# Opening of a fused convolution and two-MLP kernel: softmax in three parts, weights in column parts, other queue orders

**Profiler page.** One profiled execution on the slowest core, in us unless ns is written; L12 is line 12 of the kernel. 1 busy time (PEld: TensorE's weight loads), 2 busy tenths in 40 slices (PEclk: granted clock), 3 DMA queues, 4 the chain that ended last, 5 costly groups with the idle time before them and its releaser, 6 DMA issues.

```text
span 1535.7 us, 20409 instructions
## 1 busy us (share of the span) xinstructions
PE 1388.0 (90%) x7040; PEld 1230.3 (80%) x7040; DVE 1184.2 (77%) x1469; ACT 1056.4 (69%) x1363; POOL 390.9 (25%) x258
## 2 busy tenths in 40 slices
PE   0147899999999999999999999999999999999999
PEld 0136788898988889898888989898888989888888
DVE  7469896887878788786978788797868879697851
ACT  1157686767778676777867677776867677786741
POOL 4280605124060502305060411406050230600000
PEclk9989999999999999999999999999999999999999
DMA  6320000101010000101010010101001010000000
GB/s 175 132 80 1 29 1 1 39 1 39 0 39 0 18 21 0 39 0 39 0 39 0 0 39 0 39 0 39 0 0 39 0 39 0 11 0 11 1 11 11
DMA packets 12924, 35.77 MB, mean 23 GB/s; under 512 B 1636, under 2 KB 7522, under 8 KB 12384
## 3 DMA queue, kind: packets, MB, share of 16 engines
q1 hardware_dynamic: 12896, 35.40, 7.5%
...
## 4 chain that ended last, share of the span: by engine, by line
PE 64%; DVE 15%; issue 8%; ACT 8%; DMA 2%; POOL 1%; SPq 0%; ACTq 0%; DVEq 0%; POOLq 0%
PE dn L623 26%; DVE num L572 3%; DVE den L567 3%; PE hid L614 3%; PE hid L618 3%; PE hid L616 3%; PE hid L617 3%; PE hid L615 3%; PE val L614 3%; ACT seed L448 2%; PE val L615 2%; PE val L618 2%; PE val L616 2%; PE val L617 2%; PE gat L614 2%
## 5 line engine op out<-in xcount | busy, mean ns | idle before, releaser
L623 PE MATMUL dn<-dn_w,num 128*128 128x192 f32 x2048 | 389.1, 335 | 10.0 <-DVE num L578 10.0
L623 PEld LDWEIGHTS dn<-dn_w,num 128*128 128x128 f32 x2048 | 357.0, 196 | 29.5 <-DVE num L578 7.1
L435 ACT ACTIVATE den<-hid,coef 128x512 f32<-128x512 f32 x256 | 175.0, 684 | 195.8 <-PE hid L618 187.2
L623 PE MATMUL dn<-dn_w,glu 128*128 128x192 f32 x1536 | 280.3, 326 | 0.0
L623 PEld LDWEIGHTS dn<-dn_w,glu 128*128 128x128 f32 x1536 | 256.4, 189 | 11.6 <-issue 0.2
L395 POOL TENSOR_SCALAR rms<-rms 128x4 f32<-128x4 f32 x16 | 3.1, 193 | 1028.5 <-ACT square L460 1028.5
L556 DVE TENSOR_TENSOR num<-num,hid 128x512 f32<-128x512 f32 x256 | 175.3, 685 | 110.4 <-ACT num L437 109.3
L603 DVE TENSOR_TENSOR glu<-glu,val 128x512 f32<-128x512 f32 x192 | 131.7, 686 | 161.5 <-PE val L618 90.9
L614 PE MATMUL hid<-x_ah,up_ah 128*128 128x512 f32 x256 | 125.6, 491 | 85.6 <-DVE num L559 84.1
L437 ACT ACTIVATE num<-hid,coef 128x512 f32<-128x512 f32 x256 | 198.6, 776 | 0.0
L559 DVE SCALAR_TENSOR_TENSOR num<-num,coef,hid 128x512 f32<-128x512 f32 x256 | 190.4, 744 | 0.0
...
## 6 DMA issues: line engine op xcount, KB each, us to landing
...
```

The costliest lines, as they stand in the source:

```text
L435: act.activation(chunk(den, c % 8), h, ACT.Abs, scale=B_RAW[:, 1:2])
L623: done = pe.matmul(banks[:, j // 2, j % 2 * D:(j % 2 + 1) * D], acts[:, j * P:(j + 1) * P], w, start=first and j % 2 == 0, stop=last, skip ...
```

**Old kernel.**

| | us |
|---|---|
| median of three runs | 1536.58 (1536.55 to 1537.99) |
| the profiled execution | 1537.52 |
| its span, first to last instruction | 1535.7 |
| busy in it: TensorE, VectorE, ScalarE, GpSimd | 1388.0, 1184.2, 1056.4, 390.9 |
| granted TensorE clock, mean share of full speed | 0.982 |

**Reference program.**

```python
# x: [2, 4096, 192], weight_gen: [2, 4096, 8 heads, 7 taps]
w = softmax(weight_gen, over the 7 taps)
out[b, s, h, :] = sum_k w[b, s, h, k] * x_padded[b, s + k, h, :]     # 6 zero rows ahead of each sequence
h = out @ w_in                                                       # 192 -> 2048
P = a0 + a1 h + a2 h^2 + a3 h^3;   Q = 1 + |b0||h| + |b1| h^2
y = (P / (Q + 1e-6)) @ w_out                                         # 2048 -> 192
xn = y / sqrt(mean(y^2) + 1e-6) * rms_g
out = (silu(xn @ w_gate) * (xn @ w_val)) @ w2_out                    # 192 -> 1536 -> 192
```

**Change tried.** The softmax runs in three parts: block 0, blocks 1 and 2, blocks 3 to 15. The first two lie in `glu`, the third in `stage`, peaks and totals in space of their own. Logits of the first two parts and the small loads are issued by ScalarE; SP begins with the rows of block 0. The w_in pieces are cut by columns into a first part of 512 (pieces 0, 1; remainders by VectorE, counter `wlo0`) and the rest (2, 3); they are staged in the upper half of `num`. w_gate and w_val are pieces 4 to 7. ScalarE copies pieces 0 to 5 ahead of `x_high`; GpSimd takes no piece before `conv0_ready` and the normalised second part, then 2 to 5; pieces 6 and 7 are in the lists of iteration 0, now behind `linear` 7 and `linear` 9, and on GpSimd both ahead of the taps of block 1. `up1` 4 of block 0 waits for the pieces 2 and 3. Logits of part three are loaded after all splits; its maximum (VectorE, ahead of `horner` 0), subtraction (GpSimd, end of its list) and exp (ScalarE, ahead of `linear` 5) are in iteration 1, sum and reciprocal (VectorE, behind `horner` 8) in iteration 1 too, the product (GpSimd, end of its list) in iteration 2; SP writes them before `load(1)`. The coefficients -a and |b| are made after the second part's product. The waits of `linear` for the writes fall away; `silu` 0 has one. The diff, shortened:

```diff
 ACT_PROGRAM = program("""
...
+silu 6 2, abs 5 1, linear 13 1, root 2 1, square 4 1, linear 14 1, linear 15 1, silu 7 2, square 5 1,
+abs 6 1, x_high 0 0, abs 7 1, silu 8 2, x_high 1 0, root 3 1, square 6 1, silu 9 2, square 7 1, linear 0 0,
+linear 1 0, linear 2 0, silu 10 2, ss 0 1, linear 3 0, abs 0 0, silu 11 2, linear 4 0, xn_high 0 1,
+xn_high 1 1, abs 1 0, softmax 0 1, linear 5 0, silu 0 1, y 0 2, root 0 0, silu 1 1, linear 6 0, silu 2 1,
+linear 7 0, piece 6 0, square 0 0, abs 2 0, silu 3 1, square 1 0, abs 3 0, silu 4 1, root 1 0, linear 8 0,
+linear 9 0, piece 7 0, square 2 0, silu 5 1, square 3 0, linear 10 0, linear 11 0, abs 4 0, linear 12 0,
...
 DVE_PROGRAM = program("""
...
+softmax 0 1, horner 0 0, horner 1 0, glu 9 2, horner 2 0, glu 10 2, xn 0 1, glu 11 2, horner 3 0, xn_low 0 1,
...
+qy 0 0, py 1 0, newton 0 0, qy 1 0, glu 4 1, newton 1 0, horner 8 0, softmax 1 1, horner 9 0, py 2 0, qy 2 0,
+horner 10 0, glu 5 1, newton 2 0, horner 11 0, horner 12 0, qy 3 0, py 3 0, glu 6 1, horner 13 0, newton 3 0,
...
 POOL_PROGRAM = program("""
-piece 2 0, rms 0 2, piece 3 0, mul 0 0, piece 4 0, mul 1 0, piece 5 0, mul 2 0, add 1 0, mul 3 0, add 2 0,
-mul 4 0, add 3 0, mul 5 0, add 4 0, mul 6 0, add 5 0, add 6 0,
+piece 6 0, rms 0 2, piece 7 0, mul 0 0, mul 1 0, mul 2 0, add 1 0, mul 3 0, add 2 0, mul 4 0, add 3 0,
+mul 5 0, add 4 0, mul 6 0, add 5 0, add 6 0, softmax 1 2, softmax 0 1,
...
+ONCE = ("piece", "softmax")
...
+    PARTS = ((0, 1), (1, 3), (3, NBLK))
+    MOST = NBLK - 3
...
+        EARLY = 4 * P
...
-            ([w_in[0:DA, :]], num[:, 0:F1], up1_ah[:, :], up1_al[:, :]),
-            ([w_in[DA:D, :]] * 2, num[:, F1:2 * F1], up1_bh[:, :], up1_bl[:, :]),
+            ([w_in[0:DA, 0:EARLY]], up1_a[:, 0:EARLY], up1_ah[:, 0:EARLY], up1_al[:, 0:EARLY]),
+            ([w_in[DA:D, 0:EARLY]] * 2, up1_b[:, 0:EARLY], up1_bh[:, 0:EARLY], up1_bl[:, 0:EARLY]),
+            ([w_in[0:DA, EARLY:F1]], up1_a[:, EARLY:F1], up1_ah[:, EARLY:F1], up1_al[:, EARLY:F1]),
+            ([w_in[DA:D, EARLY:F1]] * 2, up1_b[:, EARLY:F1], up1_bh[:, EARLY:F1], up1_bl[:, EARLY:F1]),
...
-        FIRST = 2
+        BY_DVE = 2
+        LOWS = len(PIECES) - BY_DVE
...
-        NORM_COLS = ((0, 2 * SLOTS * HK), (2 * SLOTS * HK, 2 * T), (2 * T, PER * HK))
-        LOGIT_COLS = ((0, 2 * SLOTS * HK), (2 * SLOTS * HK, PER * HK))
-        peaks, totals = flat_stage[:, 0:PER * H], flat_stage[:, PER * H:2 * PER * H]
-
         def logits_of(part):
-            lo, hi = LOGIT_COLS[part]
-            return den[:, lo:hi].rearrange("p (a k) -> p a k", k=K), (hi - lo) // K
+
+            lo, hi = PARTS[part]
+            here = (flat_glu, flat_glu[:, SLOTS * HK:], flat_stage)[part]
+            return here[:, 0:(hi - lo) * SLOTS * HK]
...
+        def normalise(eng, part):
+            logits, _, total = groups_of(part)
+            eng.wait_ge(sm_inverse, part + 1)
+            eng.tensor_tensor(logits, logits, total.unsqueeze(2).broadcast_to(list(logits.shape)),
+                              ALU.mult).then_inc(sm_norm, 1)
...
-            def logits_in(part):
-                cols = slice(*LOGIT_COLS[part])
-                sp.dma_start(den[:, cols], w_rows[:, cols]).then_inc(wgen_in[part], 16)
-            logits_in(0)
-            sp.dma_start(A_RAW, a.partition_broadcast(P)).then_inc(small_in, 16)
-            sp.dma_start(B_RAW, b.partition_broadcast(P)).then_inc(small_in, 16)
-            g_col = rms_g.rearrange("(d o) -> d o", o=1)
-            sp.dma_start(G_A, g_col[0:DA, :]).then_inc(small_in, 16)
-            for half in range(2):
-                sp.dma_start(coef[half * DB:(half + 1) * DB, 13:14], g_col[DA:D, :]).then_inc(small_in, 16)
-
...
-                if n >= FIRST + 2:
-                    sp.wait_ge(wlo, n - 1)
+                if n >= BY_DVE + 4:
+                    sp.wait_ge(wlo, n - BY_DVE - 1)
...
+                sp.dma_start(x_in[:, miss:XW], x_rows[:, 0:XW - miss]).then_inc(xw_in, 16)
                 sp.wait_ge(halo0, blk + 1)
-                sp.dma_start(x_in[:, miss:XW], x_rows[:, 0:XW - miss]).then_inc(xw_in, 16)
                 for q in range(0, P, SEQ_P):
                     sp.dma_start(x_in[q + 1:q + SEQ_P, 0:miss],
                                  x_rows[q:q + SEQ_P - 1, PER * D - miss:PER * D]).then_inc(xw_in, 16)
...
             def norm_out(part):
-                cols = slice(*NORM_COLS[part])
-                sp.dma_start(w_norm[:, cols], den[:, cols]).then_inc(wnorm_out[part], 16)
+                lo, hi = PARTS[part]
+                sp.wait_ge(sm_norm, part + 1)
+                sp.dma_start(w_norm[:, lo * SLOTS * HK:hi * SLOTS * HK], logits_of(part)).then_inc(wnorm_out, 16)
 
             load_first(0)
-            load_piece(0)
-            load_piece(1)
-            logits_in(1)
+            for n in range(4):
+                load_piece(n)
+            load_piece(4)
+            load_piece(5)
             src, dst = DOWN[0]
             sp.dma_start(dst[:, :, :], src).then_inc(down_in[0], 16)
-            sp.wait_ge(smax, 6)
-            norm_out(0)
             sp.wait_ge(conv0_ready, 1)
             load_first(1)
-            sp.wait_ge(wnorm_out[0], 16)
+            norm_out(1)
+            sp.wait_ge(wnorm_out, 16)
             sp.dma_start(w_blk[:, :], w_norm[:, SLOTS * HK:2 * SLOTS * HK]).then_inc(xw_in, 16)
-            sp.wait_ge(smax, 12)
-            norm_out(1)
-            norm_out(2)
-            for n in range(FIRST, len(PIECES)):
-                load_piece(n)
+            load_piece(6)
+            load_piece(7)
             src, dst = DOWN[1]
             sp.dma_start(dst[:, :, :], src).then_inc(down_in[1], 16)
-            for part in (1, 2):
-                sp.wait_ge(wnorm_out[part], 16)
+            sp.wait_ge(wlo, LOWS)
+            lo, hi = PARTS[2]
+            sp.dma_start(logits_of(2), w_rows[:, lo * SLOTS * HK:hi * SLOTS * HK]).then_inc(wgen_in[2], 16)
...
             load(0)
+            norm_out(2)
+            sp.wait_ge(wnorm_out, 32)
             load(1)
...
-            piece_low(0, 0)
-            less_peak(pool, 1)
-            piece_low(0, 1)
+            def softmax_of_rest(_, step):
+                (less_peak, normalise)[step](pool, 2)
+
             pool.wait_ge(conv0_ready, 1)
             pool.memset(x_in[:, 0:(HALO - SLOTS) * D], 0.0).then_inc(halo0, 1)
+            pool.wait_ge(sm_norm, 2)
+            for n in range(BY_DVE, 6):
+                piece_low(0, n)
...
+            for part in range(2):
+                lo, hi = PARTS[part]
+                act.dma_start(logits_of(part), w_rows[:, lo * SLOTS * HK:hi * SLOTS * HK]).then_inc(wgen_in[part], 16)
+            act.dma_start(A_RAW, a.partition_broadcast(P)).then_inc(small_in, 16)
+            act.dma_start(B_RAW, b.partition_broadcast(P)).then_inc(small_in, 16)
+            g_col = rms_g.rearrange("(d o) -> d o", o=1)
+            act.dma_start(G_A, g_col[0:DA, :]).then_inc(small_in, 16)
+            for half in range(2):
+                act.dma_start(coef[half * DB:(half + 1) * DB, 13:14], g_col[DA:D, :]).then_inc(small_in, 16)
...
             def exponentials(part):
-                act.wait_ge(smax, part * 6 + 2)
-                part_logits = den[:, slice(*LOGIT_COLS[part])]
-                act.activation(part_logits, part_logits, ACT.Exp).then_inc(sexp, 1)
+                act.wait_ge(sm_less, part + 1)
+                act.activation(logits_of(part), logits_of(part), ACT.Exp).then_inc(sm_exp, 1)
+
+            def softmax_of_rest(_, step):
+                exponentials(2)
...
             exponentials(0)
-            piece_high(0, 0)
-            piece_high(0, 1)
+            exponentials(1)
+            for n in range(6):
+                piece_high(0, n)
             x_high(0, 0)
             x_high(0, 1)
-            exponentials(1)
             act.wait_ge(coefs, 2)
-            act.wait_ge(smax, 12)
-            act.wait_ge(wlo, FIRST)
...
+                if isinstance(blk, int) and (blk, m) == (0, 0):
+                    act.wait_ge(wnorm_out, 16)
...
-            def softmax(part):
-                logits, groups = logits_of(part)
-                peak, total = peaks[:, 0:groups], totals[:, 0:groups]
...
+            def softmax_inverse(part):
+                logits, guarded, total = groups_of(part)
+                dve.wait_ge(sm_exp, part + 1)
+                dve.tensor_reduce(total, logits, axis=AX_X, op=ALU.add).then_inc(sm_total, 1)
+                dve.wait_ge(sm_total, part + 1)
+                dve.tensor_scalar(guarded, total, 1e-9, None, ALU.add).then_inc(sm_guard, 1)
+                dve.wait_ge(sm_guard, part + 1)
+                dve.reciprocal(total, guarded).then_inc(sm_inverse, 1)
+
+            def softmax_of_rest(_, step):
+                (softmax_peak, softmax_inverse)[step](2)
+
+            def piece_low(n):
+                dve.wait_ge(whi, n + 1)
```

(34 more changed lines are left out.)

73 lines of the change are left out of this document (33 added, 40 removed).

**Estimate beforehand.** The opening was the bound: TensorE stood 36.0 us for horner 0 because ScalarE's linear 0 waited behind weight pieces and softmax. Terms -49.7 + 13.1 + 13.8 = -22.8 us gave 1514 us, eight in ten between 1500 and 1526.

**After the run.**

| | before | after |
|---|---|---|
| median of four runs, us | 1537.28 (1536.55 to 1538.12) | 1518.05 (1516.39 to 1520.11) |
| profiled execution, span | 1537.52, 1535.7 | 1517.92, 1516.1 |
| busy: TensorE, VectorE, ScalarE, GpSimd | 1388.0, 1184.2, 1056.4, 390.9 | 1395.3, 1185.2, 1058.5, 396.0 |
| granted TensorE clock | 0.982 | 0.972 |

The account below looks back on a forecast made before the run.

Parts of the forecast that it names:

- (f): Iteration 1, VectorE away ten us: TensorE runs ahead by what its rings hold, -2 us; granted clock may fall, +1.
- Opening: Start of the kernel to linear 0 of block 0: it starts at 33.7 instead of 83.44, gain 49.7 us (44 to 53).
- Block 0: Linear 0 to root 3: late splits push block 1's taps among VectorE's products, loss 13.1 us (5 to 16.4).
- Third softmax part: Moved from the opening into iterations 1 and 2, loss 13.8 us (6 to 22).
- (a): VectorE's softmax_peak(2) before horner 0 of block 1, which follows newton without a gap: +3.2 us.
- (b): GpSimd's less_peak, 5.9 us, holds rms of block 0 until just before xn needs it: free, margin 0.5 us.
- (c): ScalarE's exp and table load before linear 5: +3.5 us; VectorE's later products no longer meet taps: -2.1 us.
- (d): VectorE's softmax_inverse(2) (reduce, sum, reciprocal) after horner 8, in a stretch without VectorE gaps: +6.3 us.
- (e): GpSimd's normalise, 5.9 us, starts with the reciprocal's end; VectorE does horner 9, then stands at py 2: +3.9 us.
- rival (C): The 13 steady blocks: taps meet VectorE's products in each; 1.75 us a block eats the gain, slower, 1541 us; chance 0.04.
- (A): Light meetings: VectorE and GpSimd rarely collide, late softmax half hidden under TensorE: 1500 us; chance 0.17, with anything below.
- (B): Opening: x_high behind six pieces ties block 0 to the weights, piece 5 4.5 us late: 1521.6 to 1526 us; chance 0.21.

Follow-up runs that it names:

- the repeat: The changed kernel run once more, unaltered, beside the later experiments: 1518.65 us, ratio 0.9873 to the kernel before.
- e2: The changed kernel without the arithmetic of the softmax's third part (logits still loaded and written to the scratch): 1502.54 us, ratio 0.976.
- e7: The changed kernel without GpSimd's product of the third softmax part, weights of blocks 3 to 15 written unnormalised: 1514.83 us, ratio 0.9845.
- e3: The changed kernel with the three coefficient operations ahead of softmax_inverse(1) instead of behind normalise(1): 1515.49 us, ratio 0.9847.
- e10: The changed kernel with the third softmax part begun at block 4, made one iteration later, its product by VectorE: 1517.47 us, ratio 0.9867.

**Why the prediction was right, by its steps.**

The time fell in the range, 4 us over the value forecast, and the mechanisms came one by one as they were written down. TensorE's lower clock behind a stall was priced at 1 us in (f) and at nothing in block 0, where an error of the other sign covered it.

**Opening: 48.2 us gained, 49.7 forecast.** The taps came at 11.01 (10.0), their 13.2 us were right (13.3), and so was what keeps x_high back: piece 5's copy ended at 27.58 (26.0), and x_ready was at 29.51 (28.0). The loads were 1.5 us slower than their rate from the earlier trace rows made them, in this execution: in the repeat x_ready was at 28.14 and linear 0 at 33.85, as forecast, and in the four profiles with the same code up to root 3 (these two, e2, e7) the gain is 48.2 to 50.0. The 3.4 us for the coefficients, taken between bounds of 0 and 3.5, were 3.37 at 31.83, and e3 gives them back as 3.2.

**Block 0: 13.1 lost, 13.1 forecast, the exact match by luck.** (147.12 - 83.44) is 63.7, (112.02 - 35.23) is 76.8. The two lists of VectorE and GpSimd, written side by side with one operation each in turn, gave the meetings rightly, but two stretches were off and cancelled. The taps ended 71.9 us after linear 0 (107.09 - 35.23), where 73.5 was forecast (156.9 - 83.44). From there to root 3 it took 4.9 us, where 3.3 was forecast (160.2 - 156.9). Root 3 stands behind x_high 1, that behind the second transposes, and those behind eight matmuls of down1. These took 2.77 us at 108.05, where 1.46 is usual: TensorE had stood 7.89 us for the last tap, and its granted clock from 107 to 111 was 0.50 (1.2 GHz), while in the kernel before it was 1.00 from 142 to 147. In the repeat, e2 and e7, whose code is the same up to root 3, the loss is 14.3, 13.4 and 14.3. The Trainium skill's SBUF — State Buffer, Who interferes with whom, has the second to issue wait for the first alone; nearly all rows above agree, the 3.37 us at 31.83 and the products of 2.6 to 2.8 us alike. Two short sums of GpSimd do not: that of 107.13 in the earlier trace rows, and one issued at 103.39, which took 1.82 us for its usual 0.74 while VectorE's product, issued 0.02 us later, kept its 1.21.

**Third softmax part: 15.5 lost, 13.8 forecast.** The shift against the kernel before, root 3 being at -35.1, read at each milestone:

| from | to | step | cost | forecast |
|---|---|---|---|---|
| 147.12 | 112.02 | root 3 | | |
| 157.61 | 125.61 | (a) peak | 3.1 | 3.2 |
| 162.44 | 132.05 | (b) until ss | 1.6 | 0 |
| 170.08 | 143.10 | (c) table load and exp | 3.4 | 3.5 |
| 193.39 | 164.27 | (c) meetings that end | -2.1 | -2.1 |
| 199.88 | 177.05 | (d) sum and reciprocal | 6.3 | 6.3 |
| 202.99 | 183.53 | (e) product | 3.4 | 3.9 |
| 235.64 | 216.04 | (f) running ahead, clock | -0.1 | -1 |

The term that failed is (b). It was checked for GpSimd alone, and rightly: less_peak ended at 130.96 and rms waited 2.66 us longer for ScalarE. But TensorE had stood idle for 3.40 us, waiting for VectorE behind the peak, and then worked in part at the lower level of its clock (1.2 GHz of 2.4): the timeline of TensorE shows matmuls of 0.63 us where 0.39 is usual, and down1's eight in 2.41 (1.46 usual).

```profile
127.67 0.50 PE L651 MATMUL hid<-x_ah,up_ah 128*128 128x512 f32 x1 [3.40 <-DVE num L595]
...
129.18 0.63 PE L655 MATMUL hid<-x_b,up_bl 128*128 128x512 f32 x1
129.60 2.41 PE L660 MATMUL dn<-dn_w,num 128*128 128x192 f32 x8
...
132.31 0.39 PE L653 MATMUL hid<-x_ah,up_al 128*128 128x512 f32 x1
```

The window 126 to 133 has a granted clock of 0.76; the same stretch before the change, 158 to 163, had 1.00. From horner 0 to ss it takes 6.4 us, 4.8 before the change. The other profiles bear out that the clock sets the size: in the repeat it is 7.2 (clock 0.53 over the same window), and in e10, which has no peak here, 4.8 with no slow matmul. They do not show that it takes the peak's stall to bring the clock down: e2 has no peak either, and its distance is 5.9, with the clock down a little earlier (0.66 from 118 to 123; down1's sixteen matmuls at 118.28 took 4.50 us, in e10 2.87). No run was made that changes the clock alone. The credit of 2 us in (f) was not had, or was used up by the clock as well. On (c) the row has exp at 140.56, 0.01 us behind the end of the table load. The Trainium skill's ScalarE: Activation LUTs, What ACT_TABLE_LOAD costs, would add a drain of about 1.38 us; the 3.4 measured for load and exp leave no room for it.

**One statement was wrong and entered no sum.** "A steady block takes 85.0 us" was the width of the window in the earlier trace rows. Linear 0 of blocks 2, 3 and 4 is at 235.64, 323.91 and 412.33 before and at 216.04, 304.30 and 392.73 after: a steady block takes 88.3 to 88.4 us in both. What the sentence was used for, that these blocks don't change, holds, and rival (C), which needed 1.75 us more in each, is void. So is (A): nearly every meeting costs a whole instruction, and e2 shows the late softmax at 14 to 16 us. (B) would have the weights 4.5 us late; they were 1.5 late in the first profile and on time in the repeat.

**The whole.** -48.2 + 13.1 + 15.5 = -19.6, the forecast was -22.8; 1.5 of the difference is in the loads, 1.7 in the softmax part. This split holds for one execution. In the repeat the terms are -49.6, 14.3 and 17.3 (-18.1 before rounding): the opening is as forecast, and 1.2 are lost beyond it in block 0 and 3.5 in the softmax part.
